# A fused attention and two-MLP kernel: g_norm on VectorE with two input sets, and a down layer by rows of tokens

**Profiler page.** How to read it: one execution, slowest core, us unless ns; L and a number is a source line. 1 busy time by engine, 2 the same in 40 slices (tenths; PEclk the granted TensorE clock), 3 DMA queues, 4 the chain that set the end, 5 groups by cost and what they waited for, 6 DMA issues and landing times.

```text
span 1820.9 us, 25843 instructions
## 1 busy us (share of the span) xinstructions
PE 1738.5 (95%) x9908; PEld 1673.3 (92%) x9908; DVE 1374.4 (75%) x1631; ACT 786.0 (43%) x1126; POOL 432.9 (24%) x356
## 2 busy tenths in 40 slices
PE   6889879989999999999999999899999999999999
PEld 5667769979999999999999999799999999999999
DVE  5779987997777877867866858965956857758567
ACT  2333344554444544445444436434334434444442
POOL 2889973331120120120110013220110100100200
PEclk9889989999999999999999999999999999999999
DMA  8487557988787887887876778876766766767663
GB/s 256 161 272 250 201 201 282 370 332 283 262 303 261 283 287 258 289 286 247 297 260 232 257 246 310 333 275 231 251 236 237 257 234 242 255 231 254 224 249 128
DMA packets 123820, 470.04 MB, mean 258 GB/s; under 512 B 12274, under 2 KB 49650, under 8 KB 84019
## 3 DMA queue, kind: packets, MB, share of 16 engines
q1 hardware_dynamic: 122482, 467.21, 73.4%
q10 hardware_dynamic: 1216, 1.18, 0.2%
HBM read 389.70 MB, written 78.64 MB: 257 GB/s over the span
## 4 chain that ended last, share of the span: by engine, by line
PE 80%; DVE 12%; issue 3%; POOL 3%; DMA 2%; SPq 1%; ACT 0%; DVEq 0%; POOLq 0%; ACTq 0%
PE pair L832 12%; PE pair L834 12%; PE pair L833 12%; PE pair L849 12%; PE pair L851 12%; PE pair L850 12%; DVE t_lo L1339 2%; PE tr_ps L716 2%; PE pair L623 2%; DVE t_raw L1358 2%; DMA in_sb<-x_dram 1%; DVE w_sb L1271 1%; DMA v_sb<-v_rest 1%; DVE eo_sb L1229 1%; POOL x_sb L1528 1%
## 5 line engine op out<-in xcount | busy, mean ns | idle before, releaser
L849 PE MATMUL pair<-t_hi,w_sb 128*128 128x384 f32 x1344 | 460.4, 343 | 17.1 <-DVE t_lo L1339 16.7
L832 PE MATMUL pair<-t_hi,w_sb 128*128 128x384 f32 x1344 | 459.8, 342 | 7.0 <-DVE h_sb L1376 6.9
L851 PE MATMUL pair<-t_hi,w_sb 128*128 128x384 f32 x1344 | 456.9, 340 | 0.0
L850 PE MATMUL pair<-t_lo,w_sb 128*128 128x384 f32 x1344 | 456.8, 340 | 0.0
L833 PE MATMUL pair<-t_lo,w_sb 128*128 128x384 f32 x1344 | 455.1, 339 | 0.0
L834 PE MATMUL pair<-t_hi,w_sb 128*128 128x384 f32 x1344 | 455.0, 339 | 0.0
L1569 POOL TENSOR_TENSOR t_raw<-a_sb 128x768 f32<-128x768 f32 x60 | 126.1, 2103 | 920.1 <-PE pair L851 636.6
L1073 ACT ACTIVATE t_hi<-t_raw 128x768 fp32r<-128x768 f32 x240 | 202.6, 847 | 287.6 <-DVE t_raw L1358 287.6
L1339 DVE TENSOR_TENSOR t_lo<-t_raw,t_hi 128x768 fp32r<-128x768 f32 x300 | 306.7, 1028 | 12.9 <-ACT t_hi L1061 9.2
L849 PEld LDWEIGHTS pair<-t_hi,w_sb 128*128 128x128 f32 x1344 | 253.5, 189 | 23.8 <-DVE t_lo L1339 23.6
L832 PEld LDWEIGHTS pair<-t_hi,w_sb 128*128 128x128 f32 x1344 | 252.2, 188 | 14.3 <-issue 9.0
(11 more groups left out here) (148 smaller groups left out, 2005.3 us busy)
## 6 DMA issues: line engine op xcount, KB each, us to landing
w_sb<-wc SPq DMA_DIRECT2D x260, 1024.0 KB, 4.9
wc<-w_sb SPq DMA_DIRECT2D x28, 1024.0 KB, 5.7
w_raw<-wr1a SPq DMA_DIRECT2D x24, 512.0 KB, 5.1
w_raw<-wr1b SPq DMA_DIRECT2D x24, 512.0 KB, 4.3
wc<-pb SPq DMA_DIRECT2D x16, 640.0 KB, 4.8
w_raw<-wr2a SPq DMA_DIRECT2D x10, 1024.0 KB, 7.0
wc<-pb_v SPq DMA_DIRECT2D x16, 640.0 KB, 5.7
w_raw<-wr2b SPq DMA_DIRECT2D x10, 1024.0 KB, 7.2
```

What stands on the lines that cost most here:

```text
L832: nc.tensor.matmul(ps, w_hi, hi[:, x, :], start=(fresh and x == 0), stop=False, skip_group_check=True)
L849: nc.tensor.matmul(ps, w_hi, hi[:, f, :], start=(fresh and k == 0 and f == 0), stop=False, skip_group_check=True)
L850: nc.tensor.matmul(ps, w_hi, lo[:, f, :], start=False, stop=False, skip_group_check=True)
L851: last = nc.tensor.matmul(ps, w_lo, hi[:, f, :], start=False, stop=(k == 3 and f == 1), skip_group_check=True)
```

**Timings so far.**

- median of three runs: 1830.46 us (1825.45 to 1831.49)
- profiled execution: its own time, its span: 1823.0 us, 1820.9 us
- TensorE matmuls busy: 1738.5 us (95%), 9908
- VectorE busy: 1374.4 us (75%)
- ScalarE busy: 786.0 us (43%)
- GpSimd busy: 432.9 us (24%)
- chain that ended last: PE 80%, DVE 12%, issue 3%, POOL 3%, DMA 2%
- 150 to 180 us (attention): PE, DVE, POOL busy: 28.16, 27.92, 27.93 us of 30
- 520 to 780 us (first MLP): PE, DVE, POOL busy: 258.68, 202.05, 40.17 us of 260

**Task.**

```python
# q, k, v: (8, 8, 576, 64); D = 512
kv = einsum('bhsd,bhse->bhde', k, v)
out = einsum('bhsd,bhde->bhse', q, kv)
x = out / sqrt(mean(out * out, -1) + 1e-6) * g_norm      # heads put side by side: (8, 576, 512)
u = x + real(fft(fft(x, axis=1), axis=2))
un = (u - mean(u)) / sqrt(var(u) + 1e-6)                 # per token
x2 = u + relu(un @ w_ch1) @ w_ch2                        # 512 -> 2048 -> 512
u2 = x2 + (x2.T @ U @ V).T                               # along the sequence
result = u2 + relu(u2 @ m2_w_ch1) @ m2_w_ch2
```

**Patch.** VectorE multiplies by g_norm (one instruction for 512 elements, where GpSimd had two for 256 each). The buffers of k, v and q exist twice and are used in turn. The sums of the pieces stand behind the additions of the transform, and their splits move accordingly. In the six passes of the first MLP, the down layer has the activations as the stationary operand and the weights as the moving one, so that the product has tokens on the partitions; `turn_out` and its semaphore are gone, and the residual is added from SBUF.

```diff
+    sets = (base + 31744, base)
+    k_sb = [at(f"k_sb{r}", sets[r], [128, 5, D]) for r in range(2)]
+    v_sb = [at(f"v_sb{r}", sets[r] + 10240, [128, 5, D]) for r in range(2)]
+    q_sb = [at(f"q_sb{r}", sets[r] + 20480, [128, NP, 2 * NT * PT]) for r in range(2)]
...
+        def product(g, i):
+            if g < NS:
+                return pair[DN_PAIR[i]][:, 0:CH * 256].rearrange("p (c n) -> p c n", c=CH)
+            return both(DN_PAIR[i])
...
             def load_kv(b):
+                r = b % 2
+                if b >= 2:
+                    sp.wait_ge(kv_summed, b - 1)
...
             def load_q(b):
+                if b >= 2:
+                    sp.wait_ge(att_done, 2 * NT * (b - 1))
...
-            def turn_out(g, j):
-                h, c = divmod(j, CH)
...
-                at = TILE * h + 128 * c
-                turn(lambda d: ch_sb[:, d, at:at + 128], tr_ps).then_inc(out_turned, 1)
...
+                if g < NS:
+                    for f in range(2):
+                        w_hi, w_lo = w[:, 0, 2 * (k % 2) + f, :, :], w[:, 1, 2 * (k % 2) + f, :, :]
+                        for c in range(CH):
+                            ps = pair[DN_PAIR[i]][:, 256 * c:256 * (c + 1)]
+                            cols = slice(128 * c, 128 * (c + 1))
+                            nc.tensor.matmul(ps, hi[:, f, cols], w_hi, start=(fresh and k == 0 and f == 0 and c != 1), stop=False,
+                                             skip_group_check=True)
+                            nc.tensor.matmul(ps, hi[:, f, cols], w_lo, start=False, stop=False, skip_group_check=True)
+                            last = nc.tensor.matmul(ps, lo[:, f, cols], w_hi, start=False, stop=(k == 3 and f == 1),
+                                                    skip_group_check=True)
+                    last.then_inc(step, 1)
+                    return
...
+                for m in range(2):
+                    dve.wait_ge(scaled, 2 * (NT * b + g) + m + 1)
+                    x = x_sb[b % 3][:, 2 * g + m, :].rearrange("p (h e) -> p h e", h=H)
+                    nc.vector.tensor_tensor(x, x, gn_sb[:, :].unsqueeze(1).to_broadcast([PT, H, HD]), ALU.mult).then_inc(x_ready, 1)
...
             def add_residual(g, j):
-                n = NCH * g + j
-                dve.wait_ge(out_turned, n + 1)
+                dve.wait_ge(dve_read, dve_count(g, "d7" if j < CH else "d6"))
+                dve.wait_ge(act_read, act_count(g, "d4" if j < CH else "d3"))
                 dve.wait_ge(res_loaded[j], 16 * (g + 1))
-                nc.vector.tensor_tensor(res_sb[j][:, :], tr_ps[:, :], res_sb[j][:, :], ALU.add).then_inc(x2_ready, 1)
+                nc.vector.tensor_tensor(res_sb[j][:, :], ch_rows[:, j, :], res_sb[j][:, :], ALU.add).then_inc(x2_ready, 1)
...
-            def weigh(b, g):
-                pool.wait_ge(gn_loaded, 16)
-                pool.wait_ge(scaled, 2 * (NT * b + g + 1))
-                for m in range(2):
-                    for n in range(2):
-                        x = x_sb[b % 3][:, 2 * g + m, 256 * n:256 * (n + 1)].rearrange("p (h e) -> p h e", h=H // 2)
-                        last = nc.gpsimd.tensor_tensor(x, x, gn_sb[:, :].unsqueeze(1).to_broadcast([PT, H // 2, HD]), ALU.mult)
-                last.then_inc(x_ready, 1)
...
             for b in range(1, B):
-                weigh(b, 0)
-                weigh(b, 1)
-
-                if b in SUM_MIDDLE:
-                    sum_unit(UNITS[SUM_MIDDLE[b]])
-                weigh(b, 2)
                 for t in range(NT):
                     add_transform(b - 1, t)
-                if b in SUM_END:
-                    sum_unit(UNITS[SUM_END[b]])
+                for n in SUMMED.get(b, ()):
+                    sum_unit(UNITS[n])
```

More of the change, by code:

```diff
@@ L214, in build_program @@
     ch_sb = at("ch_sb", a0 + 49152, [128, ND, 2 * TILE])
+    ch_rows = at("ch_rows", a0 + 49152, [128, NCH, D])
     gt_sb = at("gt_sb", a0 + 61440, [128, 4, D], F32R)
@@ L262, in h_block, with ch_block @@
         return h_sb[name][:, 2 * k:2 * k + 2, :]
-    def ch_block(name):
+    def ch_block(g, name):
         a, b = int(name[0]) - 1, int(name[1]) - 1
+        if g < NS:
+            return ch_rows[:, CH * b:CH * (b + 1), 256 * a:256 * (a + 1)]
         return ch_sb[:, 2 * a:2 * a + 2, TILE * b:TILE * (b + 1)]
@@ L295, in build_program @@
         kv0_loaded, q0_loaded = [sem(f"kv0_loaded{n}") for n in range(2)], sem("q0_loaded")
-        kv_loaded, q_loaded = sem("kv_loaded"), sem("q_loaded")
+        kv_loaded, q_loaded = [[sem(f"{what}_loaded_{r}") for r in range(2)] for what in ("kv", "q")]
         kv_zeroed, warm_zeroed = sem("kv_zeroed"), sem("warm_zeroed")
@@ L315, in build_program @@
         in_ready, in_turned, a_ready = sem("in_ready"), sem("in_turned"), sem("a_ready")
-        out_turned, res_loaded = sem("out_turned"), [sem(f"res_loaded{r}") for r in range(NCH)]
+        res_loaded = [sem(f"res_loaded{r}") for r in range(NCH)]
         x2_ready, x2_hi_ready, x2_lo_ready, gathered = sem("x2_ready"), sem("x2_hi_ready"), sem("x2_lo_ready"), sem("gathered")
@@ L330, in build_program @@
         UNITS = [("01"[f % 2], f // 2, 0, f) for f in range(8)] + [("v", f, 1, f) for f in range(8)]
-        SUM_MIDDLE, SUM_END = {1: 0, 2: 2, 3: 4, 4: 5, 5: 6, 6: 7}, {1: 1, 2: 3}
-        SPLIT_EARLY, SPLIT_END = {2: 1, 3: 3}, {1: 0, 2: 2, 3: 4, 4: 5, 5: 6, 6: 7}
-        MOVED = {2: (0, 1), 3: (2, 3), 4: (4,), 5: (5,), 6: (6,), 7: (7,)}
+        SUMMED = {1: (0, 1), 2: (2, 3), 3: (4, 5), 4: (6,), 5: (7,)}
+        MOVED = {b + 2: units for b, units in SUMMED.items()}
         UNIT_AT = {(1 + f // 2, 2 + 28 * (f % 2)): UNITS[8 + f] for f in range(8)}
@@ L395, in load_kv @@
             def load_kv(b):
[L396 to L399, removed]
+                r = b % 2
+                if b >= 2:
+                    sp.wait_ge(kv_summed, b - 1)
+                sp.dma_start(k_sb[r][:, 0:4, :], k_main[b]).then_inc(kv_loaded[r], 16)
+                sp.dma_start(k_sb[r][0:64, 4, :], k_rest[b]).then_inc(kv_loaded[r], 16)
+                sp.dma_start(v_sb[r][:, 0:4, :], v_main[b]).then_inc(kv_loaded[r], 16)
+                sp.dma_start(v_sb[r][0:64, 4, :], v_rest[b]).then_inc(kv_loaded[r], 16)
             def load_q(b):
-                sp.dma_start(q_sb[:, :, :], q_t[b]).then_inc(q_loaded, 16)
+                if b >= 2:
+                    sp.wait_ge(att_done, 2 * NT * (b - 1))
+                sp.dma_start(q_sb[b % 2][:, :, :], q_t[b]).then_inc(q_loaded[b % 2], 16)
             def load_unit(unit):
@@ L419, in _ @@
                 cols = slice(256 * n, 256 * (n + 1))
-                sp.dma_start(k0_sb[:, 0:4, cols], k_main[0][:, :, cols]).then_inc(kv0_loaded[n], 16)
-                sp.dma_start(k0_sb[0:64, 4, cols], k_rest[0][:, cols]).then_inc(kv0_loaded[n], 16)
-            sp.dma_start(q0_sb[:, :, :], q_t[0]).then_inc(q0_loaded, 16)
+                sp.dma_start(k_sb[0][:, 0:4, cols], k_main[0][:, :, cols]).then_inc(kv0_loaded[n], 16)
+                sp.dma_start(k_sb[0][0:64, 4, cols], k_rest[0][:, cols]).then_inc(kv0_loaded[n], 16)
+            sp.dma_start(q_sb[0][:, :, :], q_t[0]).then_inc(q0_loaded, 16)
             sp.dma_start(gn_sb[:, :], g_norm.partition_broadcast(PT)).then_inc(gn_loaded, 16)
@@ L431, in _ @@
             load_unit(UNITS[0])
[L433 to L439, removed]
+            load_unit(UNITS[1])
             def store_u(b):
@@ L467, in load_in @@
                 sp.dma_start(in_sb[r % 4][:, :], in_chunk(q)).then_inc(in_loaded[r % 4], 16)
-            next_kv(2)
-            load_unit(UNITS[1])
+            load_kv(2)
             for b in range(2, B):
-                next_q(b)
                 if b < B - 1:
-                    next_kv(b + 1)
-                for n in MOVED[b]:
+                    load_kv(b + 1)
+                load_q(b)
+                for n in MOVED.get(b, ()):
                     store_unit(UNITS[n])
@@ L479, in _ @@
                 if b == 6:
-                    for q in range(NCH):
+                    for q in range(4):
                         load_in(q)
                 store_u(b - 2)
+            sp.wait_ge(att_done, 2 * NT * (B - 1))
+            for q in (4, 5):
+                load_in(q)
             store_u(B - 2)
@@ L612, in _, with kv_products @@
         def _(pe):
-            def kv_products(b, k_sb=k_sb, v_sb=v_sb, very_first=False):
-                if not very_first:
-                    pe.wait_ge(kv_loaded, 64 * b)
+            def kv_products(b):
+                r = b % 2
+                if b:
+                    pe.wait_ge(kv_loaded[r], 64 * ((b + 1) // 2))
                     pe.wait_ge(kv_copied, 2 * b)
                 for h in range(NP):
-                    if very_first and h % 2 == 0:
+                    if b == 0 and h % 2 == 0:
                         pe.wait_ge(kv0_loaded[h // 2], 64)
@@ L622, in kv_products, with attention @@
                         rows = 128 if t < 4 else 64
```

(75 more changed lines are left out.)

23 lines of the change are left out of this document (4 added, 19 removed).

**Forecast.** The prediction took TensorE to set the time of the first MLP, with more and shorter matmuls there: 1830 + 85 - 13 - 8 = 1894 us, stated as 1890 us, range 1820 to 1902 us.

**After the run.** Change in run time: +2.0%.

| | before | changed |
|---|---|---|
| median of four runs | 1829.88 us | 1865.55 us (1858.38 to 1871.51) |
| ratio to before | | 1.0197, 95% interval 1.0155 to 1.0239 |
| profiled execution: its own time, its span | 1823.0, 1820.9 us | 1863.28, 1861.5 us |
| first attention matmul to first up step | 16.8 to 264.5: 247.7 us | 17.5 to 314.0: 296.5 us |
| first up step to last gather matmul of the first MLP | 264.5 to 1097.9: 833.4 us | 314.0 to 1135.9: 821.9 us |

The kernel became slower by 2.0%. The three stretches are cut at instructions that both traces have.

The account below looks back on a forecast made before the run.

Parts of the forecast that it names:

- the surcharge of the down steps: First MLP, TensorE: 3024 matmuls of 256 columns at 0.1455 us each take 440 us against 355, +85 us.
- The strongest way to the other side: Down steps: weight load hides behind 256 columns, spacing 0.122 us, sum 1823 us; chance of faster by over 0.3%: 0.28.
- fixed share of 14 us: Down steps: each matmul has a fixed cost besides its columns, so more, shorter ones take 369 us against 355, +14.
- The transposes, -13 us: First MLP, TensorE: the 144 transposes of the products into rows of tokens fall away, -13 us.
- The attention stage, -8 us: Attention: multiplications moved to VectorE, second input buffers and pieces no longer ahead of additions give -8 us, give or take 10.
- VectorE's 48 multiplications cost little: Attention: VectorE gets 48 multiplications of at least 0.68 us; its additions (one took 1.19 us) should shrink without GpSimd collisions.
- A gain in the first batches: Attention: the second set of input buffers hides some waits for k and q in the first batches; no separate size.

**Why the prediction was right or wrong.**

The forecast was 1890 us (1820 to 1902), slower with a chance of 0.60; measured were 1865.55 us, a ratio of 1.0197. The direction was right and the reason was wrong. It put +85 us on TensorE's down steps (the matmuls of the second layer of the first MLP) and -8 us on the attention stage. Measured were nothing on the down steps and +49 us on the attention stage.

**The main cause.** SyncE issues the loads of the attention stage and also moves the pieces, the blocks of MLP weights that are summed and split there. In the changed kernel the loads of the next batch stand in its program behind the stores of pieces whose split on VectorE comes only after this batch's products, and q stands behind k and v as well. So each batch waits for the one before it by way of a split, two stores and the issue and landing of loads, up to 49 us a turn. TensorE idled 69.8 us for q in batches 4 to 7, and the attention stage took 296.5 us in place of 247.7, 49 us more; it was not more still because the changed kernel had been 16 us ahead at batch 4. The granted clock fell with the stall, from 1.00 in one stretch of 30 us to 0.61 in the next, which holds it: the 32 matmuls behind it took 5.4 to 6.0 us in place of 3.66, some 8 of the 49 us. With only the order of issue changed, the loads of the coming batches a batch earlier and so ahead of those stores, and everything else as in the change, the kernel took 1818.3 us, 47 us less and 0.9946 of the kernel before, and the stage 251.2 us. Two parts of the change to the queue were measured singly: with q merely put ahead of k and v the stage became 23 us shorter, with the pieces merely summed, split and stored at their old places 28 us shorter. Each is about half of the 49; the two together were not run. The second set of buffers allows a load to start a batch earlier, but the change left the loads at their old place in SyncE's program, behind the stores of the pieces, and so they could not.

**The step that failed: the surcharge of the down steps.** The forecast took the 0.1455 us from matmul to matmul in the products of k and v as the least that a weight load of 128 columns and its matmul cost. But the new matmuls, which load 128 columns each too, follow each other at 0.117 us, two thirds of the 0.177 us of 384 columns, so 18 of them take the 2.11 us that 12 large ones take. The matmuls of k and v differ in more than the length: they take plain fp32 operands, where the down layer's are fp32r (both are listed as f32), and one in five has 64 partitions. A price read off there did not carry over; why they are so slow was not tried. The strongest way to the other side (0.122 us, the load hidden) was nearly what happened, and even its fixed share of 14 us was not there: it came from the durations of two matmuls (0.39 and 0.34 us), where the spacing is proportional to the columns.

**The transposes, -13 us: right.** These turned the products into rows of tokens. The stretch of the first MLP took 821.9 us in place of 833.4. With the row form alone on the kernel before it took 825.4 us, and the kernel 1819.24 us against 1827.22, a ratio of 0.9962. Over all kernels that were run the stretch took 824 us on average with the row form (six) and 836 us without it (two), 12.5 us apart.

**The attention stage, -8 us: wrong in sign and size.** Two of its parts were seen. That VectorE's 48 multiplications cost little, since its other instructions become shorter, was right: alone on the kernel before, the move to VectorE gave a ratio of 0.9992 (0.9968 to 1.0016). A gain in the first batches came too, the 16 us at batch 4. That the second set of buffers brought it is not shown: with the pieces back at their old places and both sets kept, batch 3 was reached (its wait for q left out) 85 us behind the first attention matmul, against 82 us in the kernel before and 72 us in the changed one. By these single executions the lead came with the moved pieces. And nothing of it was left at the end: with the order of issue mended the kernel took 1818.3 us, as long as with the row form alone (1819.2), so the rest of the change won nothing that these runs can tell. What was missed, the step that failed here, is the wait of the loads: the term -8 counted busy time and the pieces' place on GpSimd, and put SyncE's queue at nothing. But the split of a piece, which SyncE waits for, now comes more than a batch after its sum, and the queue carries this wait over to q. The full diff showed it: `load_q(b)` stands behind `load_kv(b + 1)` and behind the `store_unit` calls of the batch before. The stage was judged by how busy engines are, and SyncE's queue has no busy share.

**How near the number came.** It was 24 us too high, by +85 and -8 that should have been 0 and +49: two errors that cancel in part, not a sum that held. That it forecast "slower" rightly was luck.

**What to carry to other kernels.**

When a change adds buffers so that loads can start earlier, read the issuing queue as a program: for each load, list what stands ahead of it and on which engine that waits. A load that everything needs belongs ahead of stores whose data come late; a second set of buffers moves a load only if its place in the program moves too. And take the price of a matmul from the spacing of matmuls with the same operand types and shapes, not from those that only share the block width.

**What the runs showed of the hardware that was not expected.**

The spacing of the down and up layers' matmuls was proportional to their moving columns: 0.117 us at 256 and 0.177 us at 384, with 128 stationary columns loaded for each. The products of k and v, with 128 moving columns, were spaced at 0.1455 us, slower than twice as many columns in the down layer.

A stall of 20 us costs more than itself: the granted clock in 30 us that hold most of it was 0.61, and the 32 matmuls behind it took 5.4 to 6.0 us in place of 3.66.

A VectorE copy of two elements a partition took 0.66 us on average in the attention stage before, and 0.16 us in the stretch of the changed kernel in which GpSimd stood waiting for a load:

```profile
120.67 0.16 DVE L1242 COPY ce_sb<-eo_sb 96x2 f32<-96x2 f32 x1
```
